# Gate input product of the second phase: plain product against seven products of Strassen's scheme

### What is the reference?

```python
# attention in chunks of 64 rows, per head, then:
def _moe_ref(x, g_ln, w_ch1, w_ch2):            # first phase
    mu = np.mean(x, axis=-1, keepdims=True)
    var = np.mean((x - mu) ** 2, axis=-1, keepdims=True)
    xn = (x - mu) / np.sqrt(var + 1e-06) * g_ln
    return x + np.maximum(xn @ w_ch1, 0.0) @ w_ch2

def _moe2_ref(x, w_in, conv_w, w_out):          # second phase; x: 8 x 576 x 512, w_in: 512 x 1024
    h = np.maximum(x @ w_in, 0.0)               # the gate's input product
    # conv_out: three taps along the 576 rows, zeros at both ends
    gate = 1.0 / (1.0 + np.exp(-conv_out))
    return h * gate @ w_out                     # w_out: 1024 x 512
```

### What does the change do?

A gate quad is two features (q and q + 4), two halves of the 512 input rows of `w_in`, and two column halves of a batch. Its eight block products become seven, of sums and differences of weight blocks (formed and split in the last chunk of the first phase, stored to DRAM, and streamed back for each quad) and of activation blocks (formed and split for each batch). The running sum stays in one PSUM bank; ScalarE copies it out three times per quad, and VectorE adds the copies to two other banks. The relu moves behind these sums, the copy of output tiles moves from VectorE to ScalarE, the first tap goes to ScalarE, and the loop over batches is unrolled. First and last parts of the new code:

```diff
             # TensorE
-            def gate_up(b, f, odd):
...
+            def gate_product(n, o, a, y, start, done):
+                w = wv[n % WV_SLOTS]
+                pe.wait_ge(yb_lo, SEVEN * (n // GQ) + y + 1)
+                high, low = y_part[y]
+                for k in range(2):
+                    cols = slice(k * P, (k + 1) * P)
+                    nc.tensor.matmul(o, w[:, a, 0, cols], high[:, k, :], start=start and k == 0, stop=False,
+                                     skip_group_check=True)
+                    nc.tensor.matmul(o, w[:, a, 0, cols], low[:, k, :], start=False, stop=False, skip_group_check=True)
+                    mm = nc.tensor.matmul(o, w[:, a, 1, cols], high[:, k, :], start=False, stop=k == 1,
+                                          skip_group_check=True)
+                if done is not None:
+                    mm.then_inc(done, 1)
+
+            def open_gate(n):
+                pe.wait_ge(wv_in[n % WV_SLOTS][0], 16 * (n // WV_SLOTS + 1))
...
+                gate_product(n, ps_vrun(n), V11, Y11, True, v1_done)
...
+                gate_product(n, ps_vfive(n), VS1, YT1, True, None)
+                if n < 2:
+                    pe.wait_ge(x2_done, NC * KC)
+                else:
+                    pe.wait_ge(c11_done, n - 1)
+                gate_product(n, ps_vtwo(n), V12, Y21, True, v2_done)
...
+            open_gate(0)
+            for n in range(PERIODS):
+                if n < NQ:
+                    pe.wait_ge(wv_in[n % WV_SLOTS][1], 16 * (n // WV_SLOTS + 1))
+                    pe.wait_ge(first_snap, n + 1)
+                    gate_product(n, ps_vrun(n), VS2, YT2, False, v6_done)
+                for g in tiles_of(n):          # none before period TILES_FROM = GQ + 2 = 6
+                    out_tile(g)
+                if n < NQ:
+                    pe.wait_ge(second_snap, n + 1)
+                    gate_product(n, ps_vrun(n), VS3, YT3, False, v7_done)
+                if n + 1 < NQ:
+                    open_gate(n + 1)
+                if n < NQ:
+                    pe.wait_ge(third_snap, n + 1)
+                    gate_product(n, ps_vrun(n), V22, YT4, False, v4_done)
+                    pe.wait_ge(c22_done, n + 1)
+                    gate_product(n, ps_vfive(n), VS4, Y22, False, v3_done)
             # ScalarE
+            def take_y(b, i):
...
+                if b:
+                    act.wait_ge((v1_done, v2_done, v2_done, v6_done, v7_done, v4_done, v3_done)[i], GQ * b)
+                else:
+                    act.wait_ge(v_out[1], 2 * 16)      # the weight blocks' last store
+                nc.scalar.copy(y_part[i][0][:, :, :], y_blocks[i]).then_inc(yb_hi, 1)
...
+            for i in range(4):
+                take_y(0, i)
             store_x2(NC - 1)
             act.wait_ge(taps_in, 16)
+            snap(0, v1_done, ps_vrun(0), snap_first[:, :], first_snap)
+            for i in range(4, SEVEN):
+                take_y(0, i)
+            act.wait_ge(x2_stored, 16 * NC + 16)
...
+            for n in range(PERIODS):
+                b, q = divmod(n, GQ)
+                if n < NQ:
+                    need(act, c12_done, n)
+                    snap(n, v6_done, ps_vrun(n), snap_rest[:, 0, :], second_snap)
...
             # VectorE
+            dve.wait_ge(p3_done, ALL_QUADS)
+            make_t(0, (0, 1, 2))
+            for i in range(4):
+                take_y(0, i)
             residual(NC - 1)
+            make_t(0, (3,))
+            for i in range(4, SEVEN):
+                take_y(0, i)
             dve.wait_ge(pad_done, 2 * GSLOTS)
...
+            dve.wait_ge(x2_stored, 16 * NC + 16)
+            for n in range(PERIODS):
+                b, q = divmod(n, GQ)
+                if 1 <= n <= NQ:
+                    dve.wait_ge(v3_done, n)
+                    gate_sum(n - 1, 2 * (n - 1) + 1, h_right, ps_vfive(n - 1), snap_rest[:, 0, :], c12_done)
+                if 2 <= n:
+                    gate_step(2 * (n - 2) + 1)
...
+                if 1 <= n <= NQ:
+                    tap(2 * (n - 1) + 1, 1)
+                    tap(2 * (n - 1) + 1, 2)
+                    gate_step(2 * (n - 1))
...
+                if n < NQ:
+                    dve.wait_ge(third_snap, n + 1)
+                    dve.wait_ge(v2_done, n + 1)
+                    gate_sum(n, 2 * n, h_right, ps_vfive(n), snap_rest[:, 1, :], c22_done)
+                if 1 <= n <= NQ:
+                    gate_lo(2 * (n - 1))
...
```

More of the change, by code:

```diff
@@ L187, in build @@
     stage_wo_hi = at("stage_wo_hi", [GT, D], F32R, rest_at + 4 * GT * D)
+    V_RAW, V_OUT = 4 * 2 * KC * P, 4 * SEVEN * 2 * 2 * P
+    v_raw = [at(f"v_raw{i}", [2, KC * P], F32, rest_at + i * (V_RAW + V_OUT)) for i in range(2)]
+    v_sum = [at(f"v_sum{i}", [SEVEN, 2, 2 * P], F32, rest_at + i * (V_RAW + V_OUT) + V_RAW) for i in range(2)]
+    v_part = [at(f"v_part{i}", [SEVEN, 2, 2 * P], F32R, rest_at + i * (V_RAW + V_OUT) + V_RAW) for i in range(2)]
     y_raw = place("y_raw", [KC, S])
-    assert used[0] <= rstd_at
+    y_part = [[place(f"y_part{i}{n}", [2, HB], F32R) for n in range(2)] for i in range(SEVEN)]
+    t2_raw = place("t2_raw", [2, HB])
     assert used[0] <= late_at
@@ L192, in build, with tiles_of, feature_of, gate_slot @@
     GSLOTS = 4
+    wv_second = place("wv_second", [SEVEN, 2, 2 * P], F32R)
     h_pad = place("h_pad", [GSLOTS, S + 2])
     conv = place("conv", [GSLOTS, S])
-    y_second = place("y_second", [2, KC, S], F32R)
+    snap_rest = place("snap_rest", [2, HB])
     assert used[0] <= nc.sbuf_usable_end
-    yh = [y_first[:, 0], y_second[:, 0]]
-    yl = [y_first[:, 1], y_second[:, 1]]
+    wv = (wv_first, wv_second)
+    V11, V12, VS1, VS2, VS3, VS4, V22 = range(SEVEN)
+    PARTS = (slice(0, 3), slice(3, SEVEN))
+    y_11, y_12 = y_raw[:, 0:2, 0:HB], y_raw[:, 0:2, HB:S]
+    y_21, y_22 = y_raw[:, 2:4, 0:HB], y_raw[:, 2:4, HB:S]
+    y_blocks = (y_11, y_12, y_21, t2_raw[:, :, :], t3_raw[:, :, :], t2_raw[:, :, :], y_22)
+    Y11, YT1, Y21, YT2, YT3, YT4, Y22 = range(SEVEN)
+    NQ = B * GQ
+    PERIODS = NQ + 2
+    def tiles_of(n):
+        if n < TILES_FROM:
+            return ()
+        pair, at_ = divmod(n - TILES_FROM, ROUND)
+        if n >= NQ + 1:
+            return tuple(range(pair * PAIR + TILES_OF[at_][0], B // 2 * PAIR))
+        return tuple(pair * PAIR + t for t in TILES_OF[at_])
+    def feature_of(m):
+        n, second = divmod(m, 2)
+        return n % GQ + (0 if second else GQ)
+    def gate_slot(m):
+        return m % GSLOTS
+    h_left, h_right = slice(1, 1 + HB), slice(1 + HB, 1 + S)
     ps = nc.alloc_psum_tensor("ps", [P, 8, BANK], F32)
@@ L369, in piece @@
     def piece(p):
[L371 to L379, removed]
+        f = p // 2
+        n = f // PER_LOAD * 2 + p % 2
+        if p % 2 == 0:
+            return n, w1_raw[:, f, :], w1h[:, f, :], w1l[:, f, :]
+        return n, w2_raw[:, f, :], w2h[:, f, :], w2l[:, f, :]
     def split_hi(eng, copy, p):
@@ L469, in store_combos, with load_v, store_v @@
                 sp.dma_start(wq_dram[:, q, 1, SEVEN - 4:SEVEN, :], s_lo[i][:, :, :].bitcast(F32)).then_inc(combos_out[i], 16)
+            w_in_tiles = w_in.rearrange("(k p) n -> p k n", p=P)
+            def load_v(j):
+                i = j % 2
+                sp.wait_ge(v_split, 3 * (j - 1)) if j >= 2 else None
+                for u, f in enumerate((j, j + GQ)):
+                    sp.dma_start(v_raw[i][:, u, :].rearrange("p (k n) -> p k n", k=KC),
+                                 w_in_tiles[:, :, f * P:(f + 1) * P]).then_inc(v_in[i], 16)
+            def store_v(j):
+                i = j % 2
+                sp.wait_ge(v_split, 3 * (j + 1))
+                sp.dma_start(wi_dram[:, j, :, :, :], v_part[i][:, :, :, :].bitcast(F32)).then_inc(v_out[i], 16)
             def load_quad(n):
@@ L525, in store, with load_wv @@
[L525 to L530, removed]
+                if b:
+                    sp.wait_ge(yb_lo, SEVEN * b)
+                sp.dma_start(y_raw[:, :, :], x2_dram[:, :, b * S:(b + 1) * S]).then_inc(y_in, 16)
+            def load_wv(n, part_):
+                if n >= WV_SLOTS:
+                    sp.wait_ge((v2_done, v3_done)[part_], n - WV_SLOTS + 1)
+                sp.dma_start(wv[n % WV_SLOTS][:, PARTS[part_], :, :].bitcast(F32),
+                             wi_dram[:, n % GQ, PARTS[part_], :, :]).then_inc(wv_in[n % WV_SLOTS][part_], 16)
@@ L531, in _, with store @@
+            def store(g):
+                sp.wait_ge(o_done, g + 1)
+                sp.dma_start(out[g * P:(g + 1) * P, :], o_sb[:, g % OST, :]).then_inc(o_stored[g % OST], 16)
+            store_v(0)
+            load_v(2)
+            store_v(1)
+            load_v(3)
+            store_v(2)
+            sp.wait_ge(v_out[0], 2 * 16)
             load_y(0)
+            store_v(3)
             sp.wait_ge(p3_done, ALL_QUADS)
+            sp.wait_ge(last_added, ALL_QUADS)
+            load_wv(0, 0)
@@ L533, in _ @@
+            load_wv(0, 1)
```

(274 more changed lines are left out.)

150 lines of the change are left out of this document (66 added, 84 removed).

### Where does the old version spend its time?

How to read it: one execution, slowest core, us unless ns; L and a number is a source line. 1 busy time by engine, 2 the same in 40 slices (tenths; PEclk the granted TensorE clock), 3 DMA queues, 4 the chain that set the end, 5 groups by cost and what they waited for, 6 DMA issues and landing times.

```text
span 1270.1 us, 23822 instructions
## 1 busy us (share of the span) xinstructions
PE 1256.7 (99%) x9762; PEld 1133.1 (89%) x9762; DVE 784.3 (62%) x1364; ACT 456.8 (36%) x922; POOL 127.8 (10%) x129
## 2 busy tenths in 40 slices
PE   7999999999999999999999999999999999999998
PEld 7999887888888888988988888999998998999987
DVE  6666657667667577567567657327865665656661
ACT  4733213334334334333333333226533333333330
POOL 3900186000000000000000001340000000000000
PEclk9999999999999999999999999999999999999999
DMA  9126467754654654664654647845110110111001
GB/s 356 61 75 224 128 236 280 263 222 174 240 184 174 256 195 163 242 224 168 219 211 175 218 156 269 306 167 204 47 62 26 54 70 17 62 36 42 34 17 58
DMA packets 48940, 200.58 MB, mean 158 GB/s; under 512 B 4048, under 2 KB 10192, under 8 KB 40400
## 3 DMA queue, kind: packets, MB, share of 16 engines
q1 hardware_dynamic: 44096, 189.82, 40.8%
q10 hardware_dynamic: 4752, 9.44, 1.9%
HBM read 161.50 MB, written 37.75 MB: 157 GB/s over the span
## 4 chain that ended last, share of the span: by engine, by line
PE 97%; DVE 2%; ACT 1%; issue 0%; DMA 0%; SPq 0%; DVEq 0%; ACTq 0%
PE ps L602 23%; PE ps L603 23%; PE ps L604 23%; PE ps L754 8%; PE ps L755 7%; PE ps L756 7%; PE ps L650 3%; PE ps L640 1%; PE ps L616 1%; DVE ln_sum L1263 0%; PE ps L682 0%; PE ps L683 0%; DMA k_sb<-in_kk 0%; DVE ln_sum L1323 0%; DVE xc L1330 0%
## 5 line engine op out<-in xcount | busy, mean ns | idle before, releaser
L602 PE MATMUL ps<-hh,w2h 128*128 128x512 f32 (+1 forms) x528 | 195.9, 371 | 0.0
L603 PE MATMUL ps<-hl,w2h 128*128 128x512 f32 (+1 forms) x528 | 193.8, 367 | 0.0
L604 PE MATMUL ps<-hh,w2l 128*128 128x512 f32 (+1 forms) x528 | 192.1, 364 | 0.0
L1385 DVE TENSOR_TENSOR sum_sb<-ps,snap_sb 128x256 f32<-128x256 f32 x56 | 23.8, 424 | 170.9 <-PE ps L756 170.9
L754 PE MATMUL ps<-xnh,wq 128*128 128x256 f32 x448 | 126.3, 282 | 0.7 <-DVE xnl L1348 0.7
L755 PE MATMUL ps<-xnl,wq 128*128 128x256 f32 x448 | 126.7, 283 | 0.0
L756 PE MATMUL ps<-xnh,wq 128*128 128x256 f32 x448 | 126.7, 283 | 0.0
L604 PEld LDWEIGHTS ps<-hh,w2l 128*128 128x128 f32 x528 | 99.7, 189 | 17.0
L1147 ACT ACTIVATE h_pad<-ps 128x576 f32<-128x576 f32 x64 | 41.7, 652 | 198.8 <-PE ps L604 198.7
L603 PE MATMUL ps<-wol,gh 128*128 128x512 f32 x288 | 112.4, 390 | 0.0
L604 PE MATMUL ps<-woh,gl 128*128 128x512 f32 x288 | 112.4, 390 | 0.0
(11 more groups left out here) (147 smaller groups left out, 3086.0 us busy)
## 6 DMA issues: line engine op xcount, KB each, us to landing
wq<-wq_scratch SPq DMA_DIRECT2D x56, 1792.0 KB, 7.1
qv_sb<-in_qv SPq DMA_DIRECT2D x34, 512.0 KB, 3.6
y_raw<-x_scratch SPq DMA_DIRECT2D x8, 1152.0 KB, 5.8
out<-o_sb SPq DMA_DIRECT2D x36, 256.0 KB, 2.0
k_sb<-in_kk SPq DMA_DIRECT2D x34, 256.0 KB, 4.3
w_raw<-in_w SPq DMA_DIRECT2D x8, 1024.0 KB, 12.1
x_scratch<-x_cur ACTq DMA_DIRECT2D x5, 1024.0 KB, 6.1
stage_raw<-in_w SPq DMA_DIRECT2D x16, 256.0 KB, 4.2
```

What stands on the lines that cost most here:

```text
L602: nc.tensor.matmul(o, wh, xh, start=first, stop=False)
L603: nc.tensor.matmul(o, wh, xl, start=False, stop=False)
L604: return nc.tensor.matmul(o, wl, xh, start=False, stop=last)
L1385: nc.vector.tensor_tensor(sum_22, ps_five, snap_v, ALU.add).then_inc(two_added, 1)
```

### How fast was the old version?

| what | value |
|---|---|
| median of three runs | 1272.12 us |
| the profiled execution's own time | 1271.87 us |
| its span in the trace | 1270.1 us |
| TensorE busy over the span | 1256.7 us (99%) |
| VectorE, ScalarE busy over the span | 784.3 us (62%), 456.8 us (36%) |
| share of the chain that ended last: TensorE, VectorE | 97%, 2% |
| first gate matmul starts (timeline) | 865.21 us |

### What was predicted before the run?

The prediction took the second phase to be bound by TensorE, with VectorE setting the pace in quads without a tile. Its sum was 1272 - 25 + 20 + 14 + 4 = 1285 us, in a range of 1260 to 1306.

### What happened to the run time?

Run time went up by 3.1%.

The changed kernel takes 1311.72 us (median of four runs, 1309.74 to 1312.42) against 1272.11 us (median of four as well); the ratio is 1.031, 95% interval 1.029 to 1.033. It is 39.6 us slower. The profiled execution took 1309.74 us, its span is 1307.9 us.

The account below looks back on a forecast made before the run.

Parts of the forecast that it names:

- 25 us of products gained: Second phase: 1536 gate matmuls become 1344; the 192 removed, at 0.130 us each, save 25 us on the path setting the end.
- 14 us of standing at the start of the second phase: First quad: the third product needs a snapshot made inside the loop, entered after the x2 store, so TensorE stands some 14 us.
- 20 us in the five quads without an output tile: Five periods before the first tile run at VectorE's and its hand-overs' pace, about 9.5 us instead of 5.5: 20 us lost.
- 4 us at the batch borders: Batch borders: VectorE has 10.6 us of work in a period of 11, so 4 us are added for stalls.
- the price of the store: Loop entry: ScalarE and VectorE wait until the last chunk's x2 store has landed, a transfer of 10.7 us.
- the one stand the forecast named: First quad: TensorE stands some 14 us because its third product needs a snapshot made inside the loop.
- the forecast 9.5: Quads without an output tile: each period takes about 9.5 us instead of 5.5.
- the pace on VectorE and its hand-overs: Five periods before the first tile: VectorE's work, 7.6 us a quad against 5.5 us of products, and its hand-overs set the pace.

### Why was the prediction wrong?

The forecast was 1285 us, 13 us above the kernel before: 25 us of products gained, against 14 us of standing at the start of the second phase, 20 us in the five quads without an output tile, and 4 us at the batch borders. The direction was right, and the losses lay in the stretches where the forecast had put them. But every loss was sized too small, and the kernel became 39.6 us slower, three times as much as forecast.

**The main cause.** The gain of seven products was given away before the first output tile. Up to that tile the changed kernel took 49.6 us longer (first tile at 953.17 us instead of 903.61 us); from there to the end it was 11.6 us faster. Runs show two things behind the 49.6 us: transfers in series at the start, worth 15.8 us (1311.72 to 1295.96 us with the loop over the quads entered before the last 1 MB store of the first phase had landed, and the output weights loaded later), and the elementwise work in the quads without a tile, worth another 11.3 us (1284.71 us with most of the taps, sigmoid and gating of ten features left out as well). With both taken out the first tile still came 26.3 us later than before (929.89 us); no run divides that rest.

**The gain, forecast 25 us: right as work, not as time.** 192 matmuls at 0.133 us are 25.6 us, and the rate of the others did not change. But even where the pipeline is full only 2.7 us of every two batches arrived (97.7 us instead of 100.4 us). TensorE was busy 5.6 us less there and idle 2.9 us more, in two waits of 1.46 us for the splits of the next batch, one at each batch border. The forecast had this wait, at 4 us in all. Behind the first tile there were six such waits, 8.8 us. In all some 14 us of TensorE's time is lost there: it took 351.7 us from the first tile to the last copy, where 1068 gate matmuls at 0.133 us and 864 tile matmuls at 0.226 us make 338 us. By the same count the kernel before lost 1.6 us, so this term measured some 12 us. The 5 us beside the borders were not separated by a run.

**The stand at the start, forecast 14 us: measured about 24.** From 866.0 us, 0.23 us after the start of the first phase's last matmul, to 899.3 us, 66 matmuls, 8.8 us of work, took 33.3 us. The step that failed was the price of the store of the first phase's last result (x2, 1 MB), for which ScalarE and VectorE wait ahead of the loop. It was read from the old trace as 10.7 us, and it took 17.9 us. The 10.7 us already held 4 MB of output weights in flight beside it; the change puts 3.5 MB of weight blocks ahead of these, so that the output weights start only 4.9 us before the store instead of 8.9 us, and from 870 to 890 us the DMA engines were 97 to 100% busy. With the two output-weight loads held back the store took 5.9 us, and the kernel 1303.9 us. The Trainium skill, "DMA: Bandwidth & Descriptors", section "Issuing engines are not separate DMA queues", says that transfers started by different engines run on the same DMA engines and interleave; this case agrees, since the store goes out from ScalarE's queue and the loads from the sync engine's (17.9 against 5.9 us). That the one stand the forecast named, for the copy behind the store, came out at 15.6 us, near its 14, is luck: the store was 7.2 us slower than priced, but TensorE still had products for the first 2.7 us of it. The sum had no term for two waits ahead of it, 3.2 us for the first weight block and 2.3 us for the last sums of the first phase.

**The quads without a tile, forecast 20 us: measured about 26.** 210 matmuls, 28.0 us of work, took 53.9 us, 10.8 us for a quad instead of the forecast 9.5. With the start's transfers gone the stretch was no faster (150 matmuls, 20.0 us of work, in 40 us). The forecast put the pace on VectorE and its hand-overs. From 899.3 to 948 us VectorE was 79% busy and ScalarE 70%: each waited for the other in turn, and taking 12 us of taps off VectorE gave 6.7 us.

These terms close the sum: -25.6 + 24.5 + 25.9 + 12.4 us, and 0.8 us by which the first phase ended later, make 38.0 us; the spans of the two profiled executions differ by 37.8 us.

**What the forecast left out.** TensorE's clock fell in the gaps. Behind the waits of 3.2 and 2.3 us it fell at about 875 us; it was 0.50 through the long stand, from 876 to 890 us, and 0.82 on the mean from 899.3 to 948 us. A gate matmul at the lower level took 0.24 us instead of 0.133. The Trainium skill, "TensorE: Matmul & The Clock Gate", "Part 1: The HAM clock gate", has idle and busy states at 1.2 and 2.4 GHz; the rows show these two levels (0.50 and 1.00). Idle matmuls that kept the clock up in part gave 2.8 us net. By the timeline 80 of the 276 gate matmuls ahead of the first tile followed each other 0.24 us apart, which is an estimate of 9 us of TensorE's time, inside the terms above; how much of it lay on the path is open.

### What carries over to other kernels?

A scheme with fewer matmuls pays only where TensorE is the one that waits for nothing; count its copies and sums first in the stretches that have no other TensorE work to cover them, here the start of a phase. A transfer on the critical path is not priced by its old duration when the change adds traffic beside it: list what else is in flight in that stretch, and keep loads that are needed later behind it. Moving a stage earlier moves its inputs' deadline too: weight blocks made one quad sooner waited for their loads inside the phase before and cost 8.5 us.

### What did the runs show of the hardware that was not expected?

The same 1 MB store landed after 10.7, 17.9 or 5.9 us, by what shared the DMA engines with it. With idle matmuls added, TensorE was supplied without a gap from 875.75 us on (gate matmuls, then idle ones from 878.79 us); the granted clock was still 0.50 from 876 to 880 us, and 0.95 on the mean from 880 to 890 us.
